# Attention unit loop: two buffers for x's parts, a new PSUM pair assignment for scores, a new order of loads and products

## The diff under test

XH and XL get a second buffer, chosen by u % 2, with one semaphore for each. In the sync engine's list of a step, the placing of x comes first, the load of v comes earlier, q and k are loaded for unit u+5 behind the maxima instead of unit u+4 at the start, and the early weights are loaded one block in each of steps 1 to 5 (the first ahead of the loop) instead of all six before the first maxima. Of a unit's six scores only n = 2 uses the TP pair in the loop; the others use ST, each waiting for the exponential that read ST before it. The sides of unit u+4 are made near the end of step u instead of those of u+3 at its start. The lists of TensorE, ScalarE and VectorE are reordered, in the loop and around it. NM shrinks to 8 columns, and its memset goes away.

```diff
-            XH = ph("XH", [P, HALF], F32R)
-            XL = ph("XL", [P, HALF], F32R)
+            XH = ph("XH", [P, 2, HALF], F32R)
+            XL = ph("XL", [P, 2, HALF], F32R)
...
         def score_banks(u, n):
-            return PAIR_A if 1 <= u <= UNITS - 3 and n in (0, 1, 2, 5) else PAIR_B
+            return TP[:, :, 0:HALF] if 1 <= u <= UNITS - 3 and n == 2 else ST
...
-            act.wait_ge(ld_early, 32 * EARLY_W)
+            act.wait_ge(ld_w[(u - 1) // 2], 32)
...
             load_qk(0)
             load_qk(1)
             load_qk(2)
+            load_qk(3)
+            copy_rows(0)
+            copy_rows(1)
+            load_v(0)
...
-            copy_rows(0)
-            copy_rows(1)
-            load_qk(3)
-            load_v(0)
             copy_rows(2)
             load_qk(4)
-            for f in range(EARLY_W):
-                load_weights(sp, f, ld_early)
             place_maxima(0)
+            load_weights(sp, 0, ld_w[0])
+            load_v(1)
...
             def step(u):
-                if has(u + 4):
-                    load_qk(u + 4)
                 if has(u - 2):
                     place_x(u - 2)
                 if has(u + 3):
                     copy_rows(u + 3)
+                load_v(u + 1)
                 place_maxima(u + 1)
+                if has(u + 5):
+                    load_qk(u + 5)
+                if u < EARLY_W:
+                    load_weights(sp, u, ld_w[u])
                 if has(u + 3):
                     place_masks(u + 3)
-                load_v(u + 1)
...
# TensorE, scores(u, n)
-                else:
-
-                    pe.wait_ge(nm_copied, u + 2)
+                elif n == 3 and 1 <= u <= UNITS - 3:
+                    pe.wait_ge(exp_done, NT * u + 2)
+                elif u > 0 or n > 0:
+                    pe.wait_ge(exp_done, NT * u + n)
...
             similarities(1)
-            sides(3)
             score_max(0, 0)
+            similarities(2)
             score_max(0, 1)
             score_max(0, 2)
+            sides(3)
...
             def step(u):
                 scores(u, 0)
-                if has(u + 3):
-                    sides(u + 3)
                 score_max(u + 1, 3)
+                probs_v(u - 1, 4)
+                probs_v(u - 1, 5)
+                sums(u - 1)
+                score_max(u + 1, 4)
                 scores(u, 1)
-                sums(u - 1)
-                probs_v(u - 1, 5)
-                score_max(u + 1, 4)
                 scores(u, 2)
+                score_max(u + 1, 5)
                 scores(u, 3)
-                score_max(u + 1, 5)
                 probs_v(u, 0)
-                probs_v(u, 1)
                 if has(u + 3):
                     similarities(u + 3)
                 score_max(u + 2, 0)
+                scores(u, 4)
                 turn_maxima(u + 1)
-                scores(u, 4)
+                probs_v(u, 1)
+                probs_v(u, 2)
+                score_max(u + 2, 1)
                 scores(u, 5)
-                score_max(u + 2, 1)
-                for n in (2, 3, 4):
-                    probs_v(u, n)
+                if has(u + 4):
+                    sides(u + 4)
                 score_max(u + 2, 2)
+                probs_v(u, 3)
...
# ScalarE
             def round_x(u):
                 act.wait_ge(x_made, u + 1)
-                if has(u - 1):
-                    act.wait_ge(x_placed, X_COPIES * u)
-                nc.scalar.copy(XH, X32).then_inc(x_hi, 1)
+                if has(u - 2):
+                    act.wait_ge(x_placed[u % 2], X_COPIES * (u // 2))
+                nc.scalar.copy(XH[:, u % 2], X32).then_inc(x_hi, 1)
...
             def step(u):
                 exponent(u, 0)
-                if has(u + 3):
-                    round_k(u + 3)
-                    round_q(u + 3)
+                take_out(u - 1)
+                reciprocal_sums(u - 1)
                 exponent(u, 1)
-                reciprocal_sums(u - 1)
-                take_out(u - 1)
                 exponent(u, 2)
                 exponent(u, 3)
-                round_x(u - 1)
                 if u <= 2 * EARLY_W:
                     split_early_hi(act, u)
+                round_x(u - 1)
                 copy_maxima(u + 1)
                 exponent(u, 4)
                 exponent(u, 5)
+                if has(u + 4):
+                    round_k(u + 4)
+                    round_q(u + 4)
                 if has(u + 3):
                     scale_masks(u + 3)
```

More of the change, by code:

```diff
@@ L93, in build @@
             VMEAN = ph("VMEAN", [P, 1], F32)
-            NM = ph("NM", [P, P], F32R)
-            ph("GAP_P", [P, 688], F32)
+            NM = ph("NM", [P, 8], F32)
+            ph("GAP_P", [P, 39], F32)
             ph("GAP_HH", [P, 5 * CH], F32)
@@ L159, in build @@
         pool_chain = sem("pool_chain")
-        ld_early = sem("ld_early")
         sides_ready = sem("sides_ready")
@@ L193, in build @@
         x_done = sem("x_done")
-        x_placed = sem("x_placed")
+        x_placed = [sem(f"x_placed{i}") for i in range(2)]
         div_chain = sem("div_chain")
@@ L245, in build @@
         DIRECT = 2
-        PAIR_A, PAIR_B = TP[:, :, 0:HALF], ST
         def sides_banks(u):
-            return PAIR_A if u in (0, 3) else PAIR_B
+            return ST if u in (1, 2) else TP[:, :, 0:HALF]
         def sims_bank(u):
-            return VO if u in (1, 2) else PAIR_A[:, 0] if u in (0, 3) else PAIR_B[:, 0]
+            return VO if u in (1, 2) else TP[:, 0, 0:HALF]
         def score_banks(u, n):
-            return PAIR_A if 1 <= u <= UNITS - 3 and n in (0, 1, 2, 5) else PAIR_B
+            return TP[:, :, 0:HALF] if 1 <= u <= UNITS - 3 and n == 2 else ST
         def turn_bank(u):
-            return TP[:, 0, 0:P] if 2 <= u <= UNITS - 2 else SM[:, 0, 0:P]
+            return TP[0:NT, 0, 0:P] if 2 <= u <= UNITS - 2 else SM[0:NT, 0, 0:P]
         def maxima_banks(u, n):
@@ L319, in load_later_weights @@
             if f == 14:
-                sp.wait_ge(x_placed, X_COPIES * UNITS)
+                sp.wait_ge(x_placed[0], X_COPIES * UNITS // 2)
+                sp.wait_ge(x_placed[1], X_COPIES * UNITS // 2)
             load_weights(sp, f, ld_w[f])
@@ L328, in product_in @@
             elif f == 0:
-                pe.wait_ge(x_placed, X_COPIES * UNITS)
+                pe.wait_ge(x_placed[0], X_COPIES * UNITS // 2)
+                pe.wait_ge(x_placed[1], X_COPIES * UNITS // 2)
             if n >= 4:
@@ L676, in split_hi @@
             def split_hi(i):
-                dve.wait_ge(ld_w[i], 48 if i >= EARLY_W else 16)
+                dve.wait_ge(ld_w[i], 48)
                 if i == 0:
@@ L775, in place_x @@
                         sp.dma_start(XT[to, e, x_cols(u) + x * HALF:x_cols(u) + (x + 1) * HALF].bitcast(F32),
-                                     src[x * D:x * D + D, :].bitcast(F32)).then_inc(x_placed, 16)
+                                     src[x * D:x * D + D, u % 2].bitcast(F32)).then_inc(x_placed[u % 2], 16)
             sp.dma_start(CEN, centroids.rearrange("h c d -> (h c) d")).then_inc(ld_cen, 16)
@@ L781, in _ @@
             load_qk(2)
+            load_qk(3)
+            copy_rows(0)
+            copy_rows(1)
+            load_v(0)
             sp.dma_start(COEF[:, 0:4], a.rearrange("(o n) -> o n", o=1).partition_broadcast(P)).then_inc(ld_coef, 16)
             sp.dma_start(COEF[:, 4:6], b.rearrange("(o n) -> o n", o=1).partition_broadcast(P)).then_inc(ld_coef, 16)
-            copy_rows(0)
-            copy_rows(1)
-            load_qk(3)
-            load_v(0)
             copy_rows(2)
             load_qk(4)
-            for f in range(EARLY_W):
-                load_weights(sp, f, ld_early)
             place_maxima(0)
+            load_weights(sp, 0, ld_w[0])
+            load_v(1)
             place_masks(2)
+            copy_rows(3)
             place_maxima(1)
-            load_v(1)
-            copy_rows(3)
+            load_qk(5)
             place_masks(3)
             def step(u):
-                if has(u + 4):
-                    load_qk(u + 4)
                 if has(u - 2):
@@ L851, in sides @@
                     pe.wait_ge(sims_read, 1)
-                if u >= 4:
-                    pe.wait_ge(exp_done, NT * (u - 3) if u == 4 else NT * (u - 4) + NT - 1)
+                if u == 4:
+                    pe.wait_ge(sims_read, 4)
+                if u >= 5:
+                    pe.wait_ge(nm_copied, u - 2)
                 transpose_tiles(sides_banks(u), lambda n: RAWQK[:, u % 2, n].rearrange("p s d -> p (s d)")).then_inc(sides_ready, 1)
@@ L865, in similarities @@
                 if u >= 4:
-                    pe.wait_ge(exp_done, NT * (u - 3) + 4)
+                    pe.wait_ge(exp_done, NT * (u - 3) + 3)
                 bb, h = head_of(u)
@@ L903, in turn_maxima @@
                 if 2 <= u <= UNITS - 2:
-                    pe.wait_ge(exp_done, NT * (u - 1) + 3)
-                nc.tensor.transpose(turn_bank(u), NM.bitcast(F32), IDENT).then_inc(nm_turned, 1)
```

(160 more changed lines are left out.)

## The computation

```python
# attention: q, k, v are (2, 8, 768, 64) float32; centroids (8, 16, 64)
q_assign = argmax(q_n . c_n);  k_assign = argmax(k_n . c_n)
mask = q_assign[:, :, :, None] == k_assign[:, :, None, :]
scores = where(mask, scale * q @ k.T, -1e9)
attn = exp(scores - max(scores));  attn = attn / (sum(attn) + 1e-9)
x = (attn @ v).transpose(0, 2, 1, 3).reshape(1536, 512)
# rational layer, d_ff 2048
h = x @ w_in
g = (a0 + a1*h + a2*h^2 + a3*h^3) / (1 + |b0|*|h| + |b1|*h^2 + 1e-6)
x = g @ w_out
# bilinear layer, d_ff 1024
out = ((x @ w1) * (x @ w2) @ w3) @ w_out2
```

## The kernel as it stood

| what | value |
|---|---|
| time, median of 3 runs | 788.0 us (785.58 to 788.69) |
| time of the profiled execution | 785.69 us |
| its span | 783.8 us |
| mean granted TensorE clock | 0.987 |
| busy, share of the span | PE 95%, PEld 72%, VectorE 55%, ScalarE 49%, GpSimd 41% |
| PE busy in 0 to 40 us, in stretches of 10, 10, 20 us | 10.00, 5.89, 13.33 us |
| PE busy in 200 to 240 us (attention) | 37.73 of 40 us |
| PE busy in 440 to 600 us (rational layer) | 158.89 of 160 us |

### Its profile

One profiled execution on the slowest core, in us unless ns is written; L12 is line 12 of the kernel. 1 busy time (PEld: TensorE's weight loads), 2 busy tenths in 40 slices (PEclk: granted clock), 3 DMA queues, 4 the chain that ended last, 5 costly groups with the idle time before them and its releaser, 6 DMA issues.

```text
span 783.8 us, 9833 instructions
## 1 busy us (share of the span) xinstructions
PE 747.8 (95%) x3537; PEld 564.8 (72%) x3537; DVE 434.2 (55%) x700; ACT 383.4 (49%) x652; POOL 324.4 (41%) x232
## 2 busy tenths in 40 slices
PE   4699999989999999999999999999999999999998
PEld 2355555555556678888888888878888888888886
DVE  6787778768874567677776786774431201210210
ACT  4255655556565778878666686763211010110101
POOL 4066767676776555662221223543331201210220
PEclk9699999999999999999999999999999999999999
DMA  7733345334522073000000022601100010001001
GB/s 150 189 86 82 91 107 127 82 86 114 121 67 71 20 213 107 0 1 1 1 0 2 1 88 76 226 40 60 49 1 0 1 41 13 1 14 40 0 0 54
DMA packets 54700, 47.51 MB, mean 61 GB/s; under 512 B 29728, under 2 KB 45952, under 8 KB 54656
## 3 DMA queue, kind: packets, MB, share of 16 engines
q1 hardware_dynamic: 54656, 46.94, 22.0%
HBM read 28.35 MB, written 3.15 MB: 40 GB/s over the span
## 4 chain that ended last, share of the span: by engine, by line
PE 79%; SPq 7%; DMA 5%; ACT 3%; DVE 3%; issue 3%; POOL 1%; ACTq 0%; POOLq 0%
PE psum L833 77%; DMA XT<-XL 3%; SPq L757 2%; SPq L775 2%; SPq L734 2%; DMA RAWQK<-in_k 1%; PE psum L582 1%; PE psum L838 1%; DVE psum L1350 1%; DMA OPS<-NMT 1%; DVE psum L1345 1%; ACT WE L501 1%; SPq L741 1%; SPq L759 1%; ACT P L1135 0%
## 5 line engine op out<-in xcount | busy, mean ns | idle before, releaser
L833 PE MATMUL psum<-OPS 128*128 128x384 f32 x576 | 133.3, 365 | 19.2 <-ACT NMT L1124 12.5
L833 PEld LDWEIGHTS psum<-OPS 128*128 128x128 f32 x576 | 98.7, 194 | 62.5 <-issue 27.2
L833 PE MATMUL psum<-XT,W 128*128 (+1 forms) x576 | 131.0, 389 | 0.0
L1510 POOL TENSOR_TENSOR PSUMS<-PSUMS,P 128x768 f32<-128x768 f32 x64 | 107.8, 1684 | 48.0 <-ACT P L1135 44.0
L833 PEld LDWEIGHTS psum<-XT,W 128*128 128x128 f32 x576 | 108.1, 188 | 22.5
L511 POOL TENSOR_TENSOR G<-TT,G 128x512 fp32r<-128x512 f32 x48 | 62.3, 1299 | 147.5 <-ACT G L401 147.5
L1350 DVE TENSOR_REDUCE psum<-psum 128x1 f32<-128x768 f32 x90 | 86.7, 963 | 50.2 <-PE psum L833 50.1
L1135 ACT ACTIVATE P<-psum 128x768 f32<-128x768 f32 x96 | 75.8, 809 | 45.4 <-PE psum L833 39.4
L696 DVE TENSOR_TENSOR ABF<-AS,psum 128x512 f32<-128x512 f32 x24 | 16.5, 688 | 146.8 <-ACT AS L670 146.8
L720 POOL TENSOR_TENSOR W<-ABF,W 128x512 fp32r<-128x512 f32 x24 | 30.9, 1289 | 147.2 <-DVE W L700 147.2
L833 PE MATMUL psum<-G,WSPLIT 128*128 128x512 f32 x360 | 86.5, 390 | 1.1 <-POOL G L511 1.1
(11 more groups left out here) (103 smaller groups left out, 1021.5 us busy)
## 6 DMA issues: line engine op xcount, KB each, us to landing
OPS<-OPS SPq DMA_DIRECT2D x32, 192.0 KB, 3.4
W3R<-in_moe_w SPq DMA_DIRECT2D x8, 512.0 KB, 3.3
W12RAW<-in_moe_w SPq DMA_DIRECT2D x8, 512.0 KB, 3.9
RAWQK<-in_q SPq DMA_DIRECT2D x16, 192.0 KB, 3.4
RAWQK<-in_k SPq DMA_DIRECT2D x16, 192.0 KB, 4.1
V<-in_v SPq DMA_DIRECT2D x16, 192.0 KB, 2.6
XT<-XH SPq DMA_DIRECT2D x32, 96.0 KB, 3.2
XT<-XL SPq DMA_DIRECT2D x32, 96.0 KB, 2.9
```

The costliest lines, as they stand in the source:

```text
L833: return nc.tensor.matmul(o, stationary, moving, start=start, stop=stop, skip_group_check=True)
L1510: nc.gpsimd.tensor_tensor(total, P32[:, (2 * u) % 4, :, 0:HALF] if n == 1 else total, P32[:, (2 * u + n) % 4, :, 0:HALF], ALU.add).then_in ...
```

## Expected

The prediction took TensorE, 95% busy, to bound the kernel, with only its idle time in the first 280 us to win. Loop, two start terms and pair charge: 788.0 - 9 - 2 - 2 + 2 = 777 us, range 769 to 786 us.

## Measured

Faster: a run takes 2.8% less time than it did.

The kernel after takes 764.8 us (median of 4 runs, 763.98 to 765.34) against 786.9 us for the kernel before (median of 4 runs, 785.58 to 788.69): a ratio of 0.9717, 95% interval 0.9691 to 0.9742. The prediction was 777 us with a range of 769 to 786 us, so the way was right, and the gain, 22 us, was twice the 11 us that were forecast.

The account below looks back on a forecast made before the run.

Parts of the forecast that it names:

- What bounds the kernel: Whole kernel: TensorE, 95% busy over the span; only its idle time in the first 280 us can be won back.
- The main cause: Attention loop: rounding of x waits 31.4 us for placing DMAs, delaying the maxima copy, for which the last score waits 12.5 us.
- 9 of the 12.5 us: Attention loop: two x buffers and score five on ST take back 9 of TensorE's 12.5 us wait for the maxima copy.
- The charge of 2 us for the single PSUM pair: Loop: five of six scores share one pair and wait for the exponential before; 2 us added for units where ScalarE is late.
- The start: Before the loop: 2 us gained from moving unit 3's q and k load, 2 us from the first maxima's DMA.
- the first term: Start: unit 3's q and k load, moved behind three of the first row maxima, gives 2 us.
- the second term: Start: first maxima's DMA, 4.85 us behind six weight blocks against about 3 us for x copies, gives 2 us.
- The other side: Loop: ScalarE's list delays the single pair's exponential 1.3 us in each of 13 steps, 17 us, ending at 792 us; slower 0.07.

## Looking back

### Why the prediction was right in its way and wrong in its size

**What bounds the kernel: right.** The prediction said that only idle TensorE time of the first 280 us could be won. Of the 20.5 us between the spans, 20.3 us are there when attention's last sums start; what lies behind them differs by 0.2 us.

**The main cause: named, but mis-sized.** The prediction said that the rounding of x waits for the DMAs that place the unit before, that ScalarE is therefore late with the copy of the turned maxima, and that TensorE's last score waits for that. The runs confirm it, and this is the cause of the measured outcome: with the second buffer for x alone the kernel before went from 787.2 to 767.2 us, and with x placed ahead of q, k and v alone to 767.7 us, 20 of the 22 us either way. Either part is enough: taking the second buffer out of the kernel after, which keeps the early placing of x, left it at 764.6 us. The prediction also read the placing DMAs on the chain of waits in each of the ten units; they stand there in eight.

**The step that failed is the term "9 of the 12.5 us".** The prediction let the loop give back 9 us of the 12.5 us that TensorE waits for the copy of the turned maxima; it gave 17.6 us in ten steps. The 12.5 us was the sum of TensorE's idle times that end with the copy (1.1 us of it stands before the loop and is no wait of a last score), and it was taken as the most the loop could give, with over a quarter held back. But the loop ran in a ring that was longer than TensorE's work: masks turned, scaled, five mask DMAs issued, v, q, k and x issued, x landed, x rounded, maxima copied, last score, a row maximum, and again the masks, 15.70 us for a turn against 13.93 us for TensorE's own work in a step. What a ring costs is the difference of the two periods. Both were in the trace before: the transposes of q and k start at 50.01 and 63.94 us in the one step without the wait, and at 63.94 and 220.70 us ten steps apart. (156.76 - 10 x 13.93) is 17.5 us.

Why the wait rows showed less than that: TensorE was busy 144.57 us in those 156.76 us and needed 139.17 us for ten steps in the kernel after. So 12.2 us were idle, and 5.4 us were busy time spent more slowly. Of the 12.2 us, 11.4 us are nine waits for the copy. Of the 5.4 us about 3.4 us are the clock, an estimate from its rows: the granted clock was 0.72 and 0.71 in the two stretches of 3 us from 106 to 112 us and 0.84 and 0.59 in those from 136 to 142 us, which is (0.28 + 0.29 + 0.16 + 0.41) x 3 us, each time behind a wait of 1.4 to 1.5 us for the copy. The last score's four matmuls and the two of the row-maximum product behind them took 1.71 and 2.07 us there against 1.33 us elsewhere. In the kernel after the clock is 1.00 in every stretch of 20 us from 40 to 360 us. The Trainium skill, "TensorE: Matmul & The Clock Gate", section "HAM oscillation — how this bites in real kernels", tells of a loop in which DMA waits throttle TensorE again in every pass. Here the waits are for a copy on ScalarE, and the trace shows a lower clock behind two of nine of them, so it bears that out in part only. The remaining 2 us of slower busy time are not explained by any row; ends of matmuls are modelled.

**The charge of 2 us for the single PSUM pair: not paid.** Five of six scores now wait for the exponential before them, and the prediction feared late ones. In the ten steps of the kernel after TensorE is busy for 139.17 of 139.17 us; the products that were put between the scores cover all of it. (The prediction took 1.35 us for the length of a score. That row is the last score together with a row-maximum product; a score's four matmuls alone take 0.97 us.) But the new pair is no gain by itself either: the last score moved alone, in the old order, made the kernel 800.2 us against 787.2 us, since its exponential stood behind the same copy.

**The start: 4 us forecast, 2 to 3 us measured.** The load of q and k for unit 3 was to give 2 us and the earlier maxima DMA 2 us. The first exponential came 3.1 us earlier, and the first score of the loop started 2.5 us earlier by its exponential (50.05 against 47.52 us). Of the 3.1 us, 1.2 us are there when the first maxima's DMA is issued (28.21 against 27.02 us), so the first term gave less than its 2 us, and 1.9 us come between that issue and the first exponential (6.58 against 4.69 us), about what the second term said: the wait of 1.8 us for that DMA is gone, and TensorE waits there for a row maximum on VectorE instead, 1.56 us. With two buffers for x alone, in the old order of the start, the first exponential was 2.4 us behind the kernel after and the whole kernel 2.4 us slower, 767.2 against 764.8 us, so this part is real. Which edit gives it (loads in another order, weights one block a step, other lists) no run shows.

**The other side, an exponential late by 1.3 us a step, 792 us:** did not come. In the ten steps of the kernel after, ScalarE waits 20.9 us for scores before its exponentials, and TensorE waits for nothing.

With the loop at its measured 17.6 us, no charge for the pair and 2.5 us for the start, the sum is 786.9 - 17.6 - 2.5 = 766.8 us, against 764.8 us measured. These 20.1 us answer to the 20.5 us between the two spans; the medians differ by 1.6 us more than the spans, as the trace before is of a run faster than its median (785.69 us) and the trace after of one slower (765.34 us).

### What to carry to other kernels

Where a software-pipelined loop idles a little in every step, follow the chain until it comes back to the row it started from, and compare the length of the turn with the bottleneck engine's own work in a step, best taken from a step in which the ring is not closed yet (here 15.70 against 13.93 us); the difference times the steps is what can be won, and the sum of the wait rows (12.5 us) was too small for it here (17.6 us). This ring opened at either of two places: a second buffer, or the loads of v, q and k moved out of its way, gave the same 20 us, and in the kernel with the new order the second buffer added nothing. Renaming the wait at the end of the ring, by moving the last score to other banks, cost 13 us.

### What was not expected of the hardware

The issuing of DMAs took more of the ring than the landing. In one turn of the ring the sync engine issued eleven DMAs one after the other from 79.02 to 86.43 us, about 0.67 us each with the gaps, and the twelfth took 3.15 us from the start of its issue to its landing. The Trainium skill, "DMA: Bandwidth & Descriptors", section "Issuing engines are not separate DMA queues", calls the time to initiate a DMA "usually small relative to the DMA itself"; one issue of about 0.6 us against those 3.15 us agrees with it. But eleven in a row made 7.4 us, and moving three of them (1.98 us) out of the way was worth 20 us over the kernel.

The granted clock of TensorE fell behind some waits of 1.4 to 1.5 us for the copy and not behind others like them: the six matmuls at 75.24 us, behind a wait of 1.49 us, took 1.34 us, and those at 170.10 us, behind the longest wait of 2.12 us, took 1.32 us, while those at 137.78 us, behind 1.40 us, took 2.07 us. What decides it is not shown. The price of an idle gap in a busy loop is then sometimes more than the gap.
